# Attention values by four matmuls over v's high and low parts side by side, summed outside PSUM, with the transposes in the scores' bank

**Profiler page.** One profiled execution on the slowest core, in us unless ns is written; L12 is line 12 of the kernel. 1 busy time (PEld: TensorE's weight loads), 2 busy tenths in 40 slices (PEclk: granted clock), 3 DMA queues, 4 the chain that ended last, 5 costly groups with the idle time before them and its releaser, 6 DMA issues.

```text
span 844.4 us, 12098 instructions
## 1 busy us (share of the span) xinstructions
PE 827.8 (98%) x4160; PEld 677.6 (80%) x4160; DVE 538.5 (64%) x964; ACT 349.5 (41%) x969; POOL 480.3 (57%) x384
## 2 busy tenths in 40 slices
PE   7999999999999999999999999999999999999998
PEld 3555887888888878888888788888888888888887
DVE  2888578768963687788735877798378831145620
ACT  3785445455632454456424444555244400022211
POOL 5654666767764658777746777777433443233310
PEclk9999999999999999999999999999999999999999
DMA  9872653554343444445344444543522222212001
GB/s 235 245 205 83 200 151 105 151 151 133 102 138 113 141 127 129 139 136 139 109 127 125 128 135 138 151 128 100 150 63 63 63 71 68 63 50 76 1 19 57
DMA packets 59004, 99.36 MB, mean 118 GB/s; under 512 B 8768, under 2 KB 19008, under 8 KB 58944
## 3 DMA queue, kind: packets, MB, share of 16 engines
q1 hardware_dynamic: 54528, 93.87, 40.1%
q10 hardware_dynamic: 4416, 4.72, 1.6%
HBM read 91.75 MB, written 6.82 MB: 117 GB/s over the span
## 4 chain that ended last, share of the span: by engine, by line
PE 84%; DVE 9%; ACT 3%; issue 2%; POOL 1%; DMA 1%; SPq 0%; ACTq 0%; DVEq 0%; POOLq 0%
PE unit_ps L886 64%; PE score_ps L909 5%; PE unit_ps L848 3%; PE o_ps L835 3%; PE o_ps L909 2%; PE turn_ps L909 2%; PE score_ps L814 2%; ACT probs L645 2%; PE turn_ps L822 2%; DVE probs L482 1%; DVE stats L485 1%; DVE probs L479 1%; DVE probs L494 1%; DVE stats L490 1%; ACT qk_hi L624 1%
## 5 line engine op out<-in xcount | busy, mean ns | idle before, releaser
L397 POOL TENSOR_TENSOR w_lo<-w_raw,w_hi 128x512 fp32r<-128x512 f32 x224 | 322.9, 1452 | 213.1 <-DVE w_hi L465 201.9
L886 PE MATMUL unit_ps<-x_hi,w_hi 128*128 128x512 f32 x512 | 200.9, 392 | 0.0
L886 PE MATMUL unit_ps<-x_lo,w_hi 128*128 128x512 f32 x512 | 200.2, 391 | 0.0
L886 PE MATMUL unit_ps<-x_hi,w_lo 128*128 128x512 f32 x512 | 199.4, 389 | 0.0
L886 PE MATMUL unit_ps<-g_hi,w_hi 128*128 128x512 f32 x384 | 151.5, 395 | 0.0
L886 PE MATMUL unit_ps<-g_lo,w_hi 128*128 128x512 f32 x384 | 150.5, 392 | 0.0
L886 PE MATMUL unit_ps<-g_hi,w_lo 128*128 128x512 f32 x384 | 149.6, 390 | 0.0
L465 DVE CAST w_hi<-w_raw 128x512 fp32r<-128x512 f32 x218 | 115.2, 542 | 36.7 <-PE unit_ps L886 14.0
L415 POOL TENSOR_TENSOR qk_hi<-qk_raw,qk_hi 128x448 fp32r<-128x448 f32 x48 | 60.3, 1257 | 111.0 <-ACT qk_hi L624 111.0
L886 PEld LDWEIGHTS unit_ps<-x_hi,w_lo 128*128 128x128 f32 x512 | 96.2, 188 | 20.7
L886 PEld LDWEIGHTS unit_ps<-x_hi,w_hi 128*128 128x128 f32 x512 | 96.3, 188 | 18.5 <-issue 0.2
(11 more groups left out here) (105 smaller groups left out, 1234.2 us busy)
## 6 DMA issues: line engine op xcount, KB each, us to landing
w_raw<-w SPq DMA_DIRECT2D x80, 256.0 KB, 2.8
qk_raw<-attn_qk SPq DMA_DIRECT2D x96, 208.0 KB, 4.0
w_raw<-w_in SPq DMA_DIRECT2D x64, 256.0 KB, 2.7
w_raw<-w_out SPq DMA_DIRECT2D x64, 256.0 KB, 2.6
w_raw<-w_c SPq DMA_DIRECT2D x32, 256.0 KB, 2.6
v_raw<-attn_v SPq DMA_DIRECT2D x48, 128.0 KB, 3.7
out_t<-tmp ACTq DMA_DIRECT2D x16, 256.0 KB, 3.1
m_raw<-w_last SPq DMA_DIRECT2D x8, 256.0 KB, 8.0
```

Source lines behind the costliest of these rows:

```text
L397: pool.tensor_tensor(w_lo[:, slot, :], w_raw[:, raw_slot, :], w_hi[:, slot, :].bitcast(F32), ALU.subtract).then_inc(w_lo_made, 1)
L886: last = pe.matmul(unit_ps[u % BANKS][:], w[:, s % RING, cols], m[:, k0 + k, 0:MAIN], start=first and k == 0 and n == 0, stop=final and k ...
```

**Starting point.**

| What | Before |
|---|---|
| time, median of 3 runs (us) | 847.31 |
| profiled execution, its own time (us) | 846.32 |
| its span in the trace (us) | 844.4 |
| TensorE busy (us, share) | 827.8, 98% |
| VectorE busy (us, share) | 538.5, 64% |
| ScalarE busy (us, share) | 349.5, 41% |
| GpSimd busy (us, share) | 480.3, 57% |
| granted TensorE clock | 1.0 of full speed |
| chain that ended last, TensorE's share | 84% |

**Reference program.**

```python
# q, k, v: (4 batches, 8 heads, 576, 64)
scores = q @ k.T / 8
# heads 0..3: query sees the 32 keys that end with it; heads 4..7: every fourth of the 128 that end with it
attn = softmax(where(mask, scores, -1e9))
x = (attn @ v).transpose(0, 2, 1, 3).reshape(2304, 512)
h = x @ w_in                          # 512 -> 2048
x = maximum(0.01 * h, h) @ w_out      # 2048 -> 512
c = (x @ w1) * (x @ w2) @ w3          # 512 -> 1024 -> 1024
y = c @ w_out2                        # 1024 -> 512
```

**Change tried.** A pair of heads is e = 0, 1, and a group's queries are two halves j = 0, 1. Before, one matmul multiplied v of both heads (128 columns of weights) with the probabilities of both, and half of its result was of no use; six of them, three for each j, summed in one bank. Now, for batches 1 to 3, the weights are the high and the low part of v of one head side by side, and the moving data are the high and the low part of its probabilities: one matmul for each j and e, each its own sum. Three of the four quarters of its result are wanted. ScalarE copies two of them out of PSUM, VectorE adds the third and then the two sums, and x_hi and x_lo are split from the sum in SBUF, a slot later. Batch 0 keeps the six matmuls.

The values take two banks, so the transposes of batches 1 to 3 go to a scores bank, and those of batch 0 to the second bank of the values. The scores of a group wait until the transposes of the group two before it are read, and transposes until the scores of the next group are read. Scores are two slots earlier, and queries and keys are prepared four slots ahead of them; transposes come five slots after the scores (three before), values two after the transposes as before. The normalisation is two slots after the scores (one before). GpSimd splits a slot's weights ahead of its group's parts, not behind.

```diff
@@ -92,8 +92,8 @@
 
 def batch_schedule(g):
 
-    scores = 14 + 3 * g
-    return scores, scores + 3, scores + 5
+    scores = 12 + 3 * g
+    return scores, scores + 5, scores + 7
 
 
 REST_X_AT = {6 + SLOTS * b: [b] for b in range(B - 1)}
@@ -195,20 +195,38 @@
         qk_raw = sb("qk_raw", [P, ATTN_RAW, QCOLS + KCOLS], F32)
         v_raw = sb("v_raw", [TK, ATTN_RAW, 2 * P], F32)
         qk_hi = sb("qk_hi", [P, 2, QCOLS + 2 * KCOLS], F32R)
-        v_hi = sb("v_hi", [TK, 2, 2 * P], F32R)
-        v_lo = sb("v_lo", [TK, 2, 2 * P], F32R)
+        v_parts = sb("v_parts", [TK, 2, 2, 4, D], F32R)
         probs = sb("probs", [TQ, 2, 4, TK], F32)
-        pt_hi = sb("pt_hi", [TK, 4, TQ], F32R)
-        pt_lo = sb("pt_lo", [TK, 4, TQ], F32R)
+        pt = sb("pt", [TK, 4, 2, TQ], F32R)
+        x_new = sb("x_new", [P, SEG], F32)
+        x_add = sb("x_add", [P, SEG], F32)
         stats = sb("stats", [TQ, 2, 4, 4], F32)
         mask = sb("mask", [TQ, len(MASKS), TK], F32)
         ident = sb("ident", [TQ, TQ], F32)
 
         unit_ps = [psum(f"unit_ps{i}", [P, 512]) for i in range(BANKS)]
         score_ps = psum("score_ps", [P, 2, 2, 2, TK])
-        turn_ps = psum("turn_ps", [P, 512])
-        o_ps = psum("o_ps", [P, 512])
-        rest_ps = [score_ps[:, i].rearrange("p j h k -> p (j h k)") for i in range(2)] + [turn_ps, o_ps]
+        o_ps = psum("o_ps", [P, 2, 512])
+        rest_ps = [score_ps[:, i].rearrange("p j h k -> p (j h k)") for i in range(2)] + [o_ps[:, i] for i in range(2)]
+
+
+        def v_high(b, t, j=slice(None)):
+            return v_parts[:, t, j, 0:4:3, :] if b else v_parts[:, t, j, 0:2, :]
+
+        def v_low(b, t, j=slice(None)):
+            return v_parts[:, t, j, 1:3, :] if b else v_parts[:, t, j, 2:4, :]
+
+        def turned_in(b):
+
+            bank = o_ps[0:TK, 1] if b == 0 else score_ps[0:TK, 0].rearrange("p j h k -> p (j h k)")
+            return bank[:, 0:4 * TQ].rearrange("p (n i) -> p n i", n=4)
+
+        def product(e, rows, part):
+
+            return o_ps[rows, e, 0:4 * TQ].rearrange("p (j h i) -> p j h i", j=2, h=2)[:, :, part, :]
+
+        def by_query(x, rows):
+            return x[rows, :].rearrange("p (j i) -> p j i", j=2)
 
         w_landed = [sem(f"w_landed{i}") for i in range(RAW)]
         m_landed = [sem(f"m_landed{i}") for i in range(CF)]
@@ -330,9 +349,10 @@
             def load_slots():
 
                 for n in range(B * SLOTS):
-                    for b, g in groups_at(0, n):
-                        load_qk(b, g)
-                        load_v(b, g)
+                    for group in groups_at(0, n + 1):
+                        load_qk(*group)
+                    for group in groups_at(0, n):
+                        load_v(*group)
                     if n + LOAD_LEAD >= B * SLOTS:
                         continue
                     if n + LOAD_LEAD == SLOT_Y:
@@ -399,8 +419,8 @@
 
             def low_v(b, g):
                 pool.wait_ge(v_hi_made, groups(b, g))
-                pool.tensor_tensor(v_lo[:, g % 2, :], v_raw[:, g % ATTN_RAW, :], v_hi[:, g % 2, :].bitcast(F32),
-                                   ALU.subtract).then_inc(v_lo_made, 1)
+                raw = v_raw[:, g % ATTN_RAW, :].rearrange("p (j e d) -> p j e d", j=2, e=2)
+                pool.tensor_tensor(v_low(b, g % 2), raw, v_high(b, g % 2).bitcast(F32), ALU.subtract).then_inc(v_lo_made, 1)
 
             def low_q(b, g):
                 t = g % 2
@@ -428,26 +448,29 @@
                     low_ring(splits(0, s), s % RING, s % RAW)
 
             for n in range(B * SLOTS):
-                for group in groups_at(0, n + 3):
+                if n + LEAD < B * SLOTS:
+                    low_ring(n + LEAD + 1, (n + LEAD) % RING, (n + LEAD) % RAW)
+                for group in groups_at(0, n + 4):
                     low_k(*group)
                     low_q(*group)
                 for group in groups_at(0, n - 2):
                     low_v(*group)
-                if n + LEAD < B * SLOTS:
-                    low_ring(n + LEAD + 1, (n + LEAD) % RING, (n + LEAD) % RAW)
 
         def x_pieces(x, e, g):
 
+            rows = slice(64 * e, 64 * e + 64)
+            return x_runs(x, rows, g, o_ps[rows, 0, SEG * e:SEG * e + SEG])
+
+        def x_runs(x, rows, g, source):
+
             c, m = g // SEGS, g % SEGS
-            rows = slice(64 * e, 64 * e + 64)
-            product = o_ps[rows, SEG * e:SEG * e + SEG]
             if 2 * c < H // 2:
-                return [(product, x[rows, c, SEG * m:SEG * m + SEG])]
+                return [(source, x[rows, c, SEG * m:SEG * m + SEG])]
             by_run = x[rows, c, :].rearrange("p (n r) -> p r n", r=DILATION)
             pieces = []
             for r in range(SEG * m // RUN, (SEG * m + SEG - 1) // RUN + 1):
                 q0, q1 = max(SEG * m, RUN * r), min(SEG * m + SEG, RUN * r + RUN)
-                pieces.append((product[:, q0 - SEG * m:q1 - SEG * m], by_run[:, r, q0 - RUN * r:q1 - RUN * r]))
+                pieces.append((source[:, q0 - SEG * m:q1 - SEG * m], by_run[:, r, q0 - RUN * r:q1 - RUN * r]))
             return pieces
 
 
@@ -496,14 +519,30 @@
 
             def low_pt(b, g):
                 dve.wait_ge(pt_hi_made, groups(b, g))
-                dve.tensor_tensor(pt_lo[:], turn_ps[0:TK, 0:4 * TQ].rearrange("p (n i) -> p n i", n=4),
-                                  pt_hi[:].bitcast(F32), ALU.subtract).then_inc(pt_lo_made, 1)
+                dve.tensor_tensor(pt[:, :, 1, :], turned_in(b), pt[:, :, 0, :].bitcast(F32),
+                                  ALU.subtract).then_inc(pt_lo_made, 1)
 
             def low_x(b, g):
                 dve.wait_ge(x_hi_made, groups(b, g))
                 for e in range(2):
-                    for (product, low), (_, high) in zip(x_pieces(x_lo, e, g), x_pieces(x_hi, e, g)):
-                        last = dve.tensor_tensor(low, product, high.bitcast(F32), ALU.subtract)
+                    for (whole, low), (_, high) in zip(x_pieces(x_lo, e, g), x_pieces(x_hi, e, g)):
+                        last = dve.tensor_tensor(low, whole, high.bitcast(F32), ALU.subtract)
+                last.then_inc(x_lo_made, 1)
+
+            def sum_x(b, g):
+                dve.wait_ge(x_parts_copied, groups(b - 1, g))
+                for e in range(2):
+                    rows = slice(64 * e, 64 * e + 64)
+                    dve.tensor_tensor(by_query(x_add, rows), product(e, rows, 1), by_query(x_add, rows),
+                                      ALU.add).then_inc(x_summed, 1)
+                dve.wait_ge(x_summed, 3 * groups(b - 1, g) - 1)
+                dve.tensor_tensor(x_new[:], x_new[:], x_add[:], ALU.add).then_inc(x_summed, 1)
+
+            def low_new_x(b, g):
+                dve.wait_ge(x_hi_made, groups(b, g))
+                pieces = zip(x_runs(x_lo, slice(0, P), g, x_new[:]), x_runs(x_hi, slice(0, P), g, x_new[:]))
+                for (whole, low), (_, high) in pieces:
+                    last = dve.tensor_tensor(low, whole, high.bitcast(F32), ALU.subtract)
                 last.then_inc(x_lo_made, 1)
 
             def leaky(b, f):
@@ -601,8 +640,10 @@
                 if n + LEAD < B * SLOTS:
                     high_ring(n + LEAD)
                 for group in groups_at(2, n):
-                    low_x(*group)
-                for group in groups_at(0, n - 1):
+                    sum_x(*group)
+                for group in groups_at(2, n - 1):
+                    low_new_x(*group)
+                for group in groups_at(0, n - 2):
                     normalise(*group)
                 if stage2 == "h":
                     low_g(b2, i2)
@@ -636,7 +677,8 @@
                 act.wait_ge(v_landed[g % ATTN_RAW], 16 * (g // ATTN_RAW + 1) + 16 * (GROUPS // ATTN_RAW) * b)
                 if not at_start(b, g, 2):
                     act.wait_ge(pv_done, groups(b, g - 2))
-                copy(v_hi[:, t, :], v_raw[:, g % ATTN_RAW, :]).then_inc(v_hi_made, 1)
+                raw = v_raw[:, g % ATTN_RAW, :].rearrange("p (j e d) -> p j e d", j=2, e=2)
+                copy(v_high(b, t), raw).then_inc(v_hi_made, 1)
 
             def exp(b, g):
                 t = g % 2
@@ -650,13 +692,27 @@
                 act.wait_ge(turned, groups(b, g))
                 if not at_start(b, g, 1):
                     act.wait_ge(pv_done, groups(b, g - 1))
-                copy(pt_hi[:], turn_ps[0:TK, 0:4 * TQ].rearrange("p (n i) -> p n i", n=4)).then_inc(pt_hi_made, 1)
+                copy(pt[:, :, 0, :], turned_in(b)).then_inc(pt_hi_made, 1)
 
             def high_x(b, g):
                 act.wait_ge(pv_done, groups(b, g))
                 for e in range(2):
-                    for product, high in x_pieces(x_hi, e, g):
-                        last = copy(high, product)
+                    for whole, high in x_pieces(x_hi, e, g):
+                        last = copy(high, whole)
+                last.then_inc(x_hi_made, 1)
+
+            def copy_parts(b, g):
```

(37 more changed lines are left out.)

**Predicted.** TensorE was taken to bound the kernel, busy 827.8 of 844.4 us. 847.3 - 7.8 - 4.7 = 834.8 us, with some given back for scores waiting on pt_lo, made 837 us, range 833 to 845.

**After the run.** Run time went up by 7.2%.

The changed kernel takes 908.40 us (median of five, 908.06 to 908.82), where the one before takes 847.31: a ratio of 1.0723, 95% interval 1.071 to 1.0735. It is 61 us slower, and far outside the predicted range.

A forecast was written before the change was run, and what follows sets the result against it.

The forecast's parts named there:

- two matmuls fewer in each group: Values product of the 36 attention groups: four matmuls instead of six, 72 x 0.108 = 7.8 us off TensorE's path.
- the spread schedule: Transposes five slots after the scores instead of three: TensorE's 4.7 us of waits for normalised probabilities should go.
- the new work of VectorE and ScalarE: Per group, additions and splits cost VectorE some 0.7 us more, copies and splits ScalarE 0.9; both have room on average.
- if VectorE lagged: Strongest way to end slower: each of 36 groups holds the scores 0.5 us, 18 us against 12.5 saved, 853 us; slower 0.09.
- The scores' wait for pt_lo: Transposes in a scores bank: scores of two groups on wait for pt_lo, some 1 us in each of three batches.

**Why the prediction was wrong.**

The prediction was 837 us, with a range of 833 to 845: two matmuls fewer in each group and the spread schedule were to save 12.5 us, the new work of VectorE and ScalarE was to cost next to nothing (some 1 us in each of three batches), and if VectorE lagged the end was to be 853 us. The kernel took 908.40 us.

**The main cause.** The change puts the normalisation on VectorE directly behind the split of the next weights, whose end starts a GpSimd operation, and between pt_lo of one group and the mask of the next. (pt_lo is the low part of the transposed probabilities.) There it collides with GpSimd in nearly every group: an addition on 96x4 elements and a multiplication on 96x512 take 1.01 and 1.33 us on average, where they take 0.25 and 0.69 when they are put ahead of that split. That lengthens a closed round of VectorE and ScalarE work, from one pt_lo to the next, to 10.84 us a group in stage x1, and to 14.9 at the longest in stages a and b, against about 9.4 that TensorE needs, and TensorE waits. With those three VectorE instructions moved ahead of the weight split, and all else of the change kept, the kernel took 848.88 us instead of 908.40; the same six VectorE operations from pt_lo to the next mask took 2.08 us instead of 3.89.

In this trace an operation of VectorE on data in SBUF that begins while one of GpSimd is under way can last until GpSimd's ends: the addition ended at 183.67 us, GpSimd's operation at 183.66. Who began first decided: 21 multiplications of the kernel before that met GpSimd but began ahead of it kept 0.69 us. The Trainium skill, "SBUF — State Buffer", section "SBUF: two separate sides", calls the pair of ports that the two engines share "an exclusive lock, not a bandwidth split", which whoever starts first holds for the whole instruction; of VectorE's operations it names those in a mode that uses both its ports, and those with two inputs in SBUF against a GpSimd operation that reads SBUF. The trace agrees with the lock for these two steps; whether the addition runs in such a mode no run shows.

**The sum in numbers.** The span grew by 62.5 us: time in which TensorE had nothing to run by 54.2 (70.8 less 16.6), its busy time by 8.3, though 72 matmuls are gone. With the normalisation ahead of the weights the same matmuls took 821.4 us of busy time at a full clock, so 14.7 of the 836.1 us came with the waits. The slower clock makes up about 10 of them, an estimate from the mean granted clock (0.989 over a span of 906.9 us); the rest was not taken apart. After a wait of 3.92 us the matmuls of 512 columns started 0.43 us apart, which is the lower level of TensorE's clock (1.2 of 2.4 GHz), and returned to 0.23 some three microseconds on; the stretch around has a mean granted clock of 0.72 (PEclk, the third value from the end in the row of this stretch):

```profile
217.91 1.14 PE L874 MATMUL score_ps<-qk_hi 128*96 128x256 f32 x4 [3.92 <-DVE pt L522]
218.85 0.63 PE L953 MATMUL unit_ps<-x_hi,w_hi 128*128 128x512 f32 x1
219.28 0.63 PE L953 MATMUL unit_ps<-x_lo,w_hi 128*128 128x512 f32 x1
...
220.99 0.40 PE L953 MATMUL unit_ps<-x_hi,w_lo 128*128 128x512 f32 x1
221.22 0.40 PE L953 MATMUL unit_ps<-x_hi,w_hi 128*128 128x512 f32 x1
```

```profile
216.00:222.00 6.00, 4.08 (x14) 3.46 (x15) 5.90 (x9) 2.45 (x5) 3.66 (x4) 0.72 0.46 149
```

**Step by step.**

- *Two matmuls fewer in 36 groups save 7.8 us.* Near enough: with the waits mostly out of the way, TensorE's busy time was 821.4 us against 827.8 before, 6.4 us less. It does not show in the time, which was 848.88 us.
- *The spread schedule saves the 4.7 us of waits for probabilities.* Right as a mechanism and lost in the same change: with the spread alone but the normalisation kept one slot after the scores, the kernel took 840.40 us, 6.3 less than before; with the normalisation two slots after them, as the change has it, 860.70 us. The prediction gave the later normalisation no term at all, and did not look at what stands beside it in VectorE's list.
- *The additions and copies cost 0.7 and 0.9 us a group on engines with room on average.* This is the step that failed: that work on VectorE and ScalarE costs nothing while they have room on average, the normalisation that was moved with it included. Most of the sizes were about right (355 ns for an addition from PSUM, 325 for a copy); halving the number of x_lo splits saved next to nothing, since those of 128x48 took 1010 ns beside GpSimd, where 64x48 from PSUM had taken 238. But room on average is no measure: at 65% busy VectorE was the limit, because its list and ScalarE's are run in order, and each waits for the other in turn, in a round of 10.84 us against TensorE's 9.4. With the sums and copies taken out, shared bank and late normalisation kept, the kernel took 866.82 us; but there the normalisation met GpSimd less as well (1.76 us a group for its two steps, not 2.33), so this does not price the sums alone. Shortening the round at either place gave back 41.6 or 59.5 us of the 61; the savings do not add up, since the round only has to fall under TensorE's time.
- *The scores' wait for pt_lo, 1 us in each of three batches, at worst 0.5 us a group.* The wait was the right one to name, and the 853 us named for a lagging VectorE had the right direction at too small a size: it came to 49.0 us in 27 groups, 1.8 us each. But it shows the lag and does not make it: with the transposes in a bank that the scores don't use (a kernel that leaves out the values of one head), the time was 910.03 us, the round stayed at 10.85 us, and TensorE waited 33.9 us at the values for x_lo instead. Where the lag can grow from group to group, it finds the next wait.

**What stays open.** With the normalisation ahead of the weights the kernel is still 0.24% slower than before (848.88 us, interval of the ratio 1.0015 to 1.0033), and 15.0 us of waits for pt_lo are left. How much of that is the shared bank and how much the sums was not tried; with six matmuls and the late normalisation the shared bank made a difference of 6.1 us. So no run shows that the four matmuls pay: the best time with them is 848.88 us, and 840.40 us was reached with the six, the spread schedule and the early normalisation. In that kernel the late normalisation cost 20.3 us although its two steps were hardly longer (1.76 us a group against 1.63), so its place in the round has a price apart from the collision; how the 59.5 us divide between what the collision adds and what the other VectorE steps gained or lost in the new order was not tried.

**What to carry to other kernels.**

When two engines with lists in order feed each other, add up the closed round from one instruction to its next turn, and compare that with the bottleneck's time for the same work; busy shares don't show it, and a chain of waits without the bottleneck engine in it does. Before moving a VectorE step on SBUF data, see which GpSimd operation the step ahead of it sets off: here the order of three instructions was worth 59.5 us. And when a wait is blamed on a shared buffer, give it a buffer of its own once: if the time stays and the wait moves, the lag is made elsewhere.

**What the hardware showed that was not expected.**

The time of a VectorE operation under collision has little to do with its size: the addition on 96x4 elements had a mean of 1005 ns in the changed kernel, 336 before, and 250 with the order mended. The reciprocal beside it (96x4, 0.17 us), the maximum (96x512 from SBUF, 0.68 us) and the mask steps that read PSUM (0.68 us) kept their times while GpSimd worked, so not every operation on SBUF data is held up. Collisions also moved when the order changed: with the normalisation ahead of the weights, the addition of the two sums (128x192, from SBUF) rose from 400 to 759 ns.
